# Softmax row sums in PSUM and one step earlier, in a fused attention and MLP kernel

**Profile.** How to read it: one execution, slowest core, us unless ns; L and a number is a source line. 1 busy time by engine, 2 the same in 40 slices (tenths; PEclk the granted TensorE clock), 3 DMA queues, 4 the chain that set the end, 5 groups by cost and what they waited for, 6 DMA issues and landing times.

```text
span 848.3 us, 16158 instructions
## 1 busy us (share of the span) xinstructions
PE 836.8 (99%) x5846; PEld 759.9 (90%) x5846; DVE 647.5 (76%) x1448; ACT 520.3 (61%) x1148; POOL 84.4 (10%) x177
## 2 busy tenths in 40 slices
PE   8999999999999999999999999999999999999998
PEld 6777999999999999999999999899889989899996
DVE  7999888886696775786766787777787677677665
ACT  7999454432343333344333887877787777787775
POOL 7999400000000000000000000000000000000000
PEclk9999999999999999999999999999999999999999
DMA  7776736457679779769868556555575655675522
GB/s 245 253 255 183 254 117 245 173 170 276 226 271 321 254 244 322 275 238 317 288 242 295 182 198 200 182 171 194 189 254 181 200 183 175 211 241 177 191 75 75
DMA packets 72190, 185.34 MB, mean 218 GB/s; under 512 B 7216, under 2 KB 19760, under 8 KB 70064
## 3 DMA queue, kind: packets, MB, share of 16 engines
q1 hardware_dynamic: 71248, 183.23, 64.2%
q10 hardware_dynamic: 864, 1.08, 0.4%
HBM read 141.82 MB, written 42.47 MB: 217 GB/s over the span
## 4 chain that ended last, share of the span: by engine, by line
PE 89%; DVE 7%; POOL 2%; issue 1%; ACT 1%; DVEq 0%; POOLq 0%
PE psum L740 40%; PE psum L774 23%; PE psum L779 15%; PE psum L781 8%; DVE probs L1152 3%; POOL probs L528 2%; DVE pt L1172 1%; DVE guarded L1161 1%; PE psum L632 1%; PE psum L679 1%; PE psum L574 1%; DVE x L1180 0%; ACT probs L861 0%; DVE x L1179 0%; PE psum L591 0%
## 5 line engine op out<-in xcount | busy, mean ns | idle before, releaser
L740 PE MATMUL psum<-xt_hi,comb 128*128 128x384 f32 x1344 | 381.3, 336 | 0.2
L740 PEld LDWEIGHTS psum<-xt_hi,comb 128*128 128x128 f32 x1344 | 246.4, 188 | 10.7 <-DVE hidden_sum L1284 0.4
L774 PE MATMUL psum<-wout,g_hi 128*128 128x512 f32 x576 | 178.4, 391 | 0.0
L1338 DVE TENSOR_TENSOR g_lo<-work,g_hi 128x384 fp32r<-128x384 f32 x192 | 102.4, 552 | 74.1 <-ACT g_hi L971 72.7
L779 PE MATMUL psum<-g_hi,wout 128*128 128x512 f32 x384 | 148.8, 391 | 0.0
L971 ACT ACTIVATE g_hi<-work 128x384 fp32r<-128x384 f32 x192 | 97.6, 519 | 70.1 <-DVE work L1333 42.2
L740 PE MATMUL psum<-x_lo,comb 128*128 128x384 f32 x384 | 128.6, 335 | 0.0
L774 PEld LDWEIGHTS psum<-wout,g_hi 128*128 128x128 f32 x576 | 107.2, 188 | 19.0
L774 PE MATMUL psum<-wout,g_lo 128*128 128x512 f32 x288 | 113.2, 393 | 0.0
L781 PE MATMUL psum<-g_hi,wout 128*128 128x256 f32 x384 | 107.5, 280 | 0.0
L884 ACT ACTIVATE part_a<-psum 128x384 f32<-128x384 f32 x48 | 23.6, 491 | 125.5 <-PE psum L740 125.5
(11 more groups left out here) (99 smaller groups left out, 1267.6 us busy)
## 6 DMA issues: line engine op xcount, KB each, us to landing
comb<-comb SPq DMA_DIRECT2D x80, 768.0 KB, 5.6
wout<-wout SPq DMA_DIRECT2D x48, 512.0 KB, 3.3
comb<-comb SPq DMA_DIRECT2D x8, 1792.0 KB, 6.8
comb<-kept SPq DMA_DIRECT2D x8, 1792.0 KB, 6.9
wout_raw<-w_out SPq DMA_DIRECT2D x48, 256.0 KB, 5.7
comb<-comb SPq DMA_DIRECT2D x40, 256.0 KB, 3.2
v_raw<-v SPq DMA_DIRECT2D x16, 512.0 KB, 3.5
raw<-w_in SPq DMA_DIRECT2D x32, 256.0 KB, 7.2
```

The source lines that it names most:

```text
L740: last = pe.matmul(psum[:, H_BANK + i % 2, 0:NH], wi, mi[:, k, :], start=first, stop=True, skip_group_check=True)
L774: last = pe.matmul(psum[:, Y_BANK + c, :], g[:, r, tok], w, start=start and m == 0, stop=True, skip_group_check=True)
L1338: dve.tensor_tensor(g_lo[:, r, cols], work[i][:], g_hi[:, r, cols].bitcast(F32), ALU.subtract)\
```

**Starting point.**

| | before |
|---|---|
| time, median of 3 runs | 850.15 us (850.1 to 851.2) |
| profiled execution: its own time | 850.42 us |
| profiled execution: span | 848.3 us |
| PE busy | 836.8 us, 99% |
| DVE busy | 647.5 us, 76% |
| ACT busy | 520.3 us, 61% |
| POOL busy | 84.4 us, 10% |

**Task.**

```python
# _attn_ref: q, k, v are (4, 8, 576, 64), window 128
scores = scale * np.matmul(q, k.transpose(0, 1, 3, 2))
scores = np.where(mask, scores + bias[None], -1000000000.0)
scores = scores - np.max(scores, axis=-1, keepdims=True)
attn = np.exp(scores)
attn = attn / (np.sum(attn, axis=-1, keepdims=True) + 1e-09)
return np.matmul(attn, v)
...
# then two MLPs on the 2304 x 512 result
h = np.maximum(x @ w_in, 0.0); x = h * h @ w_out
h = x @ w_in;                  x = h * np.cos(h) @ w_out
```

**Patch.** The guarded row sums of pairs 0 to 14 are written into the first nine columns of the PSUM columns that held the raw scores of unit 1 of the slot's own pair, after its bias step has read them. The last pair keeps the SBUF tile. In slots 4 to 15 the guard and the reciprocal stand in front of the sixth bias step and not the seventh (in slot 1, the fifth and not the fourth). Pair 12 joins the pairs with three copies on ScalarE: in slot 14 ScalarE copies fill 3 as well, and all three copies stand one unit earlier; VectorE loses that copy.

```diff
+GUARD_IN = 1
...
-ACT_THIRDS = range(2, 10)
+ACT_THIRDS = [*range(2, 10), 12]
...
-        guarded = place("guarded", [P, 2, 16], F32, rest_at)
+        guarded = place("guarded", [P, 16], F32, rest_at)
...
-                    elif s - 2 > max(ACT_THIRDS) and n in (2, 3):
+                    elif s > 3 and s - 2 not in ACT_THIRDS and n in (2, 3):
                         copy_pt(s - 2, 2 * (n - 2))
...
-                dve.tensor_scalar(guarded[:, r, 0:UNITS], row_sum[:, r, 0:UNITS], 1e-9, None, ALU.add)\
-                    .then_inc(guard_ready, 1)
+                if p < PAIRS - 1:
+                    dve.wait_ge(biased, UNITS * (p + 1) + ORDER.index(GUARD_IN) + 1)
+                    to = score_of(GUARD_IN)[:, 0:UNITS]
+                else:
+                    to = guarded[:, 0:UNITS]
+                dve.tensor_scalar(to, row_sum[:, r, 0:UNITS], 1e-9, None, ALU.add).then_inc(guard_ready, 1)
                 dve.wait_ge(guard_ready, p + 1)
-                dve.reciprocal(inverse[:, r, 0:UNITS], guarded[:, r, 0:UNITS]).then_inc(inverse_ready, 1)
+                dve.reciprocal(inverse[:, r, 0:UNITS], to).then_inc(inverse_ready, 1)
...
-                    if s >= 1 and n == (3 if s == 1 else 6):
+                    if s >= 1 and n == (4 if s == 1 else 5 if s >= 4 else 6):
                         invert_sums(s - 1)
-                    if s == 2 and n == 8 or s - 2 > max(ACT_THIRDS) and n == 6:
+                    if s == 2 and n == 8 or s > 3 and s - 2 not in ACT_THIRDS and n == 6:
                         copy_pt(s - 2, 3)
                     bias_scores(s, n, u)
```

**Predicted.** Attention was taken as bound by a full VectorE (61.1 of 62 us), with ScalarE's idle time capping the gain: 2.8 - 0.3 = 2.5 us at best, some 1.7 us likely, giving 848.4 us, range 846.9 to 850.2.

**After the run.**

| | before | after |
|---|---|---|
| time, median of 15 runs | 850.61 us (850.03 to 851.25) | 849.03 us (847.75 to 850.81) |
| profiled execution: its own time | 850.42 us | 850.25 us |
| profiled execution: span | 848.3 us | 848.2 us |

The account below looks back on a forecast made before the run.

Parts of the forecast that it names:

- the guard's wait for GpSimd: Attention slots: guard takes 467 ns, standing until GpSimd's instruction is done; written to PSUM, about 0.2 us.
- The forecast saving on VectorE: Over twelve attention slots VectorE saves some 3 us by the faster guard, and 0.28 us more by slot 14's copy.
- "The reciprocal does not" wait: In slot 10 the guard stands until GpSimd's instruction is done; the reciprocal of the same shape, 215 ns, does not.
- GpSimd's 0.37 us in front of each pair: Inverse is ready before GpSimd's previous instruction ends, so GpSimd's idle 0.37 us in front of each pair goes too.
- "VectorE is full": In the attention part VectorE is busy 61.1 of 62 us, with ScalarE (59.2) and GpSimd (57.3) close behind.
- ScalarE's idle time as the ceiling, 2.8 us less the copy's 0.3: Attention: ScalarE has only 2.8 us idle in 62 and takes on slot 14's copy, so at best about 2.5 us gained.
- "I take some 1.7 us as likely, since part of its idle time is spent on transposes.": Of the 2.5 us at best, some 1.7 us is likely, as part of ScalarE's idle time goes on TensorE-dependent transposes.
- "GpSimd's last products end attention": End of attention: GpSimd's last 18 products end it, and start earlier by what was gained before them.
- The strongest way to the other side: Earlier guard awaits last exponential, slot 14's third copy its transposes; 0.2 us in ten slots beyond the gain, 852 us; slower 0.11.

**Why the prediction was right, and where not.**

The prediction was 848.4 us, a gain of 1.7 us on the 850.15 known then, with a range of 846.9 to 850.2 and a chance of 0.5 each for a gain above 0.2% and for anything else; measured were 849.03 us beside a kernel before of 850.61, a gain of 1.6 us or 0.19%, at the very edge of that 0.2%. The direction and the main cause were right. That the size came out within 0.2 us was partly luck: the main part alone was worth more, and a loss that was not foreseen took the difference.

- **Main cause: the guard's wait for GpSimd is gone.** The forecast was about 0.2 us for a guard written to PSUM; it took 165 ns where it had taken 467. With this part of the change alone the kernel took 847.8 us against 850.2, 2.4 us less. The guard alone moved one step earlier gave 0.8 us, the third copy in slot 14 alone nothing that can be measured. The forecast saving on VectorE, some 3 us over twelve slots, was sized too small: the sixteen guards took 4.7 us less, nearly all of it in the nine slots in which they had stood. The Trainium skill, page "SBUF — State Buffer", section "Who interferes with whom", lists tensor_scalar among the VectorE operations that can take the port pair shared with GpSimd, and says that the one which issues first holds it for the whole instruction. The traces agree: written to SBUF the guard took 0.99 us and ended 0.03 us behind the GpSimd instruction it had met; written to PSUM, in the same position, it took 0.17 us.
- **"The reciprocal does not" wait.** True, but the rows behind it could not show it: in the kernel before, 15 of the 16 reciprocals started while GpSimd stood idle. With the guard left out, eleven of sixteen reciprocals from SBUF to SBUF started while a GpSimd instruction ran, and took 201 to 216 ns.
- **GpSimd's 0.37 us in front of each pair.** Right: in the kernel after, GpSimd runs from its products in slot 5 to those in slot 11 without an idle stretch. From pair 4's products to pair 11's it needs 35.4 us where it needed 37.9, 0.35 us in each of seven slots.
- **"VectorE is full", and so bounds.** This step was half wrong. VectorE was busy for 61.1 of 62 us, but a part of that was the guard standing still for GpSimd: 7.5 us in sixteen guards against 2.8 after. In slots 5 to 11, as the rows read, the path ran round through GpSimd: wide instruction, guard held until it ends, reciprocal (GpSimd idle for 0.37 us from its wide instruction's end, in all seven slots), products. With the guard left out altogether, VectorE had some 0.2 us a slot less to do than with the guard in PSUM, 1.4 us in seven slots, and only 0.5 us of it showed in them.
- **ScalarE's idle time as the ceiling, 2.8 us less the copy's 0.3.** What was measured agrees: the best kernels gained 2.4 to 2.6 us. From 34 to 60 us ScalarE was busy for 24.60 of 26 us in the kernel before, 25.99 after, 25.97 with the guard in PSUM alone and 26.00 with no guard. GpSimd was as full in two of these (26.00 after and with no guard, 25.81 with the guard in PSUM alone), so that ScalarE was what stopped them is not shown.
- **"I take some 1.7 us as likely, since part of its idle time is spent on transposes."** The size was nearly right and the reason wrong. ScalarE's waits for transposes between 26 and 88 us fell from 1.3 to 0.2 us, so that share was cashed. What ate the rest is a collision that the prediction didn't see. As GpSimd starts its products earlier, VectorE reaches its 128x768 difference in slot 12 only when GpSimd's last product is running, GpSimd's own difference goes ahead of it, and it takes 2.12 us and not 1.07. ScalarE waits 1.03 us behind it and GpSimd 2.57. The stretch from pair 11's products to pair 14's became 0.5 us longer (17.67 against 17.17) where the guard in PSUM alone shortened it to 16.79. With that difference made 0.8 us earlier, ahead of two copies, the kernel took 848.12 us against 850.66, 2.5 us less. By the medians 1.0 us of the gain was lost there, and by the traces 1.1 us in that stretch (16.57 us against 17.67); the intervals of the two totals overlap.
- **The end.** GpSimd's last 18 products took 10.5 us and not 11.1, yet the stretch behind their start grew from 24.4 to 25.0 us. The chain of waits ran over these products before, and after over VectorE's list of the last pairs, so "GpSimd's last products end attention" was true before and is not after. In the other kernels this stretch took 24.4 to 24.5 us or 24.9 to 25.0, and in three of them (guard in PSUM alone, guard one step earlier alone, the two together without the third copy) the chain ran over TensorE's own instructions; what the 0.5 us are was not tested.
- **The strongest way to the other side** was the guard standing for the last exponential, and a third copy waiting for its transposes. Neither showed: VectorE waited for no exponential in slots 4 to 15 of the kernel after, and the copy alone moved the time by 0.3 us within an interval of 0.9996 to 1.0014.

**What to carry to other kernels.**

A busy share doesn't tell work from standing still. Where a tiny instruction takes longer than a like one of its shape, look at which instruction of the neighbour ends with it; then count that time to the neighbour and draw the path again before saying which engine bounds. And when a wait is taken out, every pair of instructions that share the port with it moves against each other: look for the next one that now meets, since moving one instruction ahead of two copies in one slot was worth some 1 us here, against the 1.6 us that the change itself brought.

**What the runs showed of the hardware.**

When VectorE and GpSimd both want to go, it matters which instruction of GpSimd is running as VectorE arrives. A 128x768 VectorE difference reached during a product that was not the last got in behind it (1.07 to 1.16 us long in five kernels, with the nine products stretched from 3.5 to 4.2 us). Reached during the last product, it stood also for GpSimd's next instruction, a 128x384 difference of 1.00 us, though it had started before that (2.11 to 2.21 us in three kernels). A 128x9 guard from SBUF to SBUF (a tensor_scalar) took 161 to 1001 ns, the longest times where it met a 128x1024 GpSimd instruction. A reciprocal of the same shape, from SBUF to SBUF too, did not wait: with the guard left out, eleven of sixteen started while a GpSimd instruction ran, one of them 0.35 us into such a 128x1024 instruction, and they took 201 to 216 ns. Why the two differ was not tested. The Trainium skill, page "SBUF — State Buffer", section "Who interferes with whom", says that a VectorE instruction with two SBUF inputs contends with a GpSimd instruction that reads SBUF, and that the order of issue decides which one blocks; the trace agrees on the contention, but not on the order by the recorded starts: of the VectorE difference started at 68.25 us and GpSimd's started at 68.54, GpSimd's went through first.
